# Filling an idle DMA gap with late weights and reordering the start of the last layer

## What was changed

Four of the twelve pieces of w123 are loaded into the space of the attention probabilities as soon as these are no longer read, and wout is loaded in one piece behind them; both come ahead of the later expert weights. Their maxima are taken between the experts. The last expert's hidden layer is done in two halves with the expert before it in between. The sums of g stay in six PSUM banks and are split from there, instead of being copied out first. At the start of the last layer g's first four blocks are split before the first maxima, and TensorE's loop takes `project` ahead of the `hidden` of two blocks later.

```diff
+        EARLY_W = 4
+        def w_piece(n):
+            return w_sb[:, (n // 2 + FB - EARLY_W // 2) % FB, n % 2 * 2:n % 2 * 2 + 2]
...
+        ps_g = [bank[n] for n in (3, 0, 1, 2, 4, 5)]
...
+            sp.wait_ge(summed, QUANTA)
+            for n in range(EARLY_W):
+                load_w(n)
             sp.wait_ge(slots_done, GROUPS - 1)
-            sp.dma_start(wout_a, wout_rows[:, 0:GT, :]).then_inc(wout_a_in, 16)
+            sp.dma_start(wout_sb, wout.rearrange("(b p) n -> p b n", p=P)).then_inc(wout_in, 16)
             for n in range(EARLY, 4 * EXPERTS):
...
-                if n == EARLY + 8:
-                    sp.wait_ge(h1_done, 4)
-                    sp.dma_start(wout_b, wout_rows[:, GT:FB, :]).then_inc(wout_b_in, 16)
             sp.wait_ge(mm2_done, 5)
-            for n in range(2 * FB):
...
+            for n in range(EARLY_W, 2 * FB):
+                load_w(n)
...
+            e = EXPERTS - 2
+            expert_turn(e)
+            expert_hidden(e + 1, range(0, 2))
+            expert_out(e)
+            turn_combine(4)
+            expert_hidden(e + 1, range(2, 4))
+            expert_turn(e + 1)
+            expert_out(e + 1)
...
             def hidden(g, f):
                 if isinstance(g, int) and g == 0:
-                    if f % 2:
-                        pe.wait_ge(g_raw_done, FB)
-                    pe.wait_ge(g_ready, f + 1)
-                    pe.wait_ge(cT_in_sb, 5)
+                    pe.wait_ge(g_ready, (1, 4, FB, FB, FB, FB)[f])
...
             hidden(0, 0)
-
             hidden(0, 1)
-            keep_warm(4, bank[6])
+            pe.wait_ge(h_done, 1)
+            keep_warm(3, bank[7])
             for f in range(FB):
-                hidden((f + 2) // FB, (f + 2) % FB)
                 for m in range(2):
                     project(0, 0, 3 * FB * m + 3 * f, 3)
+                hidden((f + 2) // FB, (f + 2) % FB)
...
-            greatest_w123(0)
-            greatest_w123(1)
+            for n in range(EARLY_W, EARLY_W + 3):
+                greatest_w123(n)
...
             g_high(0)
-            copy_sum(FB - 1)
-            for f in range(1, AHEAD):
-                g_high(f)
+            g_high(1)
+            copy_part(FB - 1)
+            g_high(2)
+            g_high(3)
             first(0, 0)
+            g_high(4)
+            g_high(5)
+            high(0, 0, 0)
             first(0, 1)
-            high(0, 0, 0)
-            act.wait_ge(g_raw_done, FB)
             for f in range(1, FB):
-                if f + AHEAD - 1 < FB:
-                    g_high(f + AHEAD - 1)
                 first((f + 1) // FB, (f + 1) % FB)
                 high(0, 0, f)
             first(1, 1)
```

More of the change, by code:

```diff
@@ L37 @@
 WARM = 12
-AHEAD = 3
 SCALE = DH ** -0.5
@@ L87, in soft_moe_kernel @@
         y_sb = [ring_part(512) for _ in range(4)]
-        g_raw = ring_part(FB * 384).rearrange("p (f n) -> p f n", f=FB)
         g_part = [ring_part(384) for _ in range(2)]
@@ L93, in soft_moe_kernel @@
         later[0] = (4 * EXPERTS - EARLY) * UNIT
-        wout_b = ring_part((FB - GT) * D).rearrange("p (f n) -> p f n", f=FB - GT)
         wout_hi, wout_lo = (ring_part(FB * D // 2).bitcast(F16).rearrange("p (f n) -> p f n", f=FB)
@@ L97, in soft_moe_kernel @@
         assert later[0] <= RING * UNIT
-        work = sb("work", [P, 6032])
+        X_END = 6032
+        work = sb("work", [P, X_END + (FB - GT) * D])
         place = [0]
@@ L107, in soft_moe_kernel @@
         logitT = here(2 * P)
-        place[0] = work.shape[1] - 4 * 2 * D
+        place[0] = X_END - 4 * 2 * D
         x_sb = [here(2 * D) for _ in range(4)]
@@ L120, in soft_moe_kernel @@
         h1 = here(256)
[L122 to L126, removed]
+        wout_sb = work[:, X_END - GT * D:].rearrange("p (f n) -> p f n", f=FB)
+        assert place[0] <= X_END - GT * D
         warm = sb("warm", [P, 512], F16)
@@ L189, in soft_moe_kernel, with h_bank @@
         ps_so = bank[6]
+        ps_g = [bank[n] for n in (3, 0, 1, 2, 4, 5)]
+        def h_bank(g, f, i):
+            return bank[(3, 6, 7)[i]] if isinstance(g, int) and g == f == 0 else bank[3 - 3 * (f % 2) + i]
         consts = sem("consts")
@@ L200, in soft_moe_kernel @@
         w_in = [sem(f"w_in{n}") for n in range(2 * FB)]
-        wout_a_in = sem("wout_a_in")
-        wout_b_in = sem("wout_b_in")
+        wout_in = sem("wout_in")
         s_done = sem("s_done")
@@ L260, in soft_moe_kernel @@
         g_done = sem("g_done")
-        g_raw_done = sem("g_raw_done")
         w123_step = sem("w123_step")
@@ L340, in _, with load_w @@
                 sp.dma_start(unit[n], experts[n]).then_inc(unit_in[n], 16)
-            wout_rows = wout.rearrange("(b p) n -> p b n", p=P)
+            def load_w(n):
+                f, blocks = n // 2, slice(n % 2 * 2, n % 2 * 2 + 2)
+                sp.dma_start(w_piece(n), w123[f].rearrange("p (b n) -> p b n", b=DB)[:, blocks])\
+                    .then_inc(w_in[n], 16)
+            sp.wait_ge(summed, QUANTA)
+            for n in range(EARLY_W):
+                load_w(n)
             sp.wait_ge(slots_done, GROUPS - 1)
-            sp.dma_start(wout_a, wout_rows[:, 0:GT, :]).then_inc(wout_a_in, 16)
+            sp.dma_start(wout_sb, wout.rearrange("(b p) n -> p b n", p=P)).then_inc(wout_in, 16)
             for n in range(EARLY, 4 * EXPERTS):
@@ L348, in _ @@
                 sp.dma_start(unit[n], experts[n]).then_inc(unit_in[n], 16)
-                if n == EARLY + 8:
-                    sp.wait_ge(h1_done, 4)
-                    sp.dma_start(wout_b, wout_rows[:, GT:FB, :]).then_inc(wout_b_in, 16)
             sp.wait_ge(mm2_done, 5)
-            for n in range(2 * FB):
-                f, blocks = n // 2, slice(n % 2 * 2, n % 2 * 2 + 2)
-                sp.dma_start(w_sb[:, f, blocks], w123[f].rearrange("p (b n) -> p b n", b=DB)[:, blocks])\
-                    .then_inc(w_in[n], 16)
+            for n in range(EARLY_W, 2 * FB):
+                load_w(n)
             def store(g, m):
@@ L543, in arrived, with expert_hidden @@
                     pe.wait_ge(unit_in[4 * e + i], 16)
-            def expert_hidden(e):
-                wait(pe, h1_in_sb, e - 1)
-                for b in range(DB):
+            def expert_hidden(e, blocks=range(DB)):
+                if blocks[0] == 0:
+                    wait(pe, h1_in_sb, e - 1)
+                for b in blocks:
                     if b % 2 == 0:
                         if e == 7:
-                            keep_warm(2 + b, bank[7])
+                            keep_warm(2, bank[7])
                         arrived(e, b // 2)
@@ L558, in expert_hidden @@
                         mm.then_inc(h1_half, 1)
-                mm.then_inc(h1_done, 1)
+                if b == DB - 1:
+                    mm.then_inc(h1_done, 1)
             def expert_turn(e):
@@ L577, in expert_out @@
                     if half and e == 7:
-                        turn_combine(4)
-                        keep_warm(1, bank[7])
+                        keep_warm(2, bank[7])
                     arrived(e, 2 + half)
@@ L587, in _ @@
             expert_hidden(0)
-            for e in range(EXPERTS):
+            for e in range(EXPERTS - 2):
                 expert_turn(e)
-                if e + 1 < EXPERTS:
-                    expert_hidden(e + 1)
+                expert_hidden(e + 1)
                 expert_out(e)
+            e = EXPERTS - 2
[6 more added lines that the diff above has]
+            expert_out(e + 1)
             keep_warm(4, bank[7])
@@ L611, in g_blocks @@
                     mm = pe.matmul(bank[6 + f % 2][32 * b:32 * b + 32, 0:384], slot_outT[:, b, :],
-                                   w_sb[:, f, b, :], start=True, stop=True,
+                                   w_piece(2 * f + b // 2)[:, b % 2, :], start=True, stop=True,
                                    tile_position=(0, 32 * b))
@@ L617, in g_sum @@
                 pe.wait_ge(part_in_sb, f + 1)
-                wait(pe, g_raw_done, f - 1)
-                pe.matmul(bank[f % 2][:, 0:384], sel[:, :, :].rearrange("p r s -> p (r s)"), g_part[f % 2],
+                if f == 0:
+                    pe.wait_ge(cT_in_sb, 5)
+                pe.matmul(ps_g[f][:, 0:384], sel[:, :, :].rearrange("p r s -> p (r s)"), g_part[f % 2],
                           start=True, stop=True).then_inc(g_done, 1)
@@ L624, in hidden @@
                 if isinstance(g, int) and g == 0:
-                    if f % 2:
-                        pe.wait_ge(g_raw_done, FB)
-                    pe.wait_ge(g_ready, f + 1)
-                    pe.wait_ge(cT_in_sb, 5)
+                    pe.wait_ge(g_ready, (1, 4, FB, FB, FB, FB)[f])
                 wait(pe, h_done, FB * g + f - 1)
                 for i in range(3):
-                    mm = pe.matmul(bank[3 - 3 * (f % 2) + i][:, :], g_split[:, 384 * f + P * i:384 * f + P * i + P],
+                    mm = pe.matmul(h_bank(g, f, i)[:, :], g_split[:, 384 * f + P * i:384 * f + P * i + P],
```

(73 more changed lines are left out.)

## The program it belongs to

```python
attn = softmax(q @ k.T / 8) @ v                       # chunks of 64 tokens
x = attn.reshape(4608, 512)
logits = x @ phi                                      # 32 slots
slot_in = softmax(logits, axis=0).T @ x
slot_out[e] = relu(slot_in[e] @ w1[e]) @ w2[e]        # 8 experts, 4 slots each
x = softmax(logits, axis=1) @ slot_out
h = maximum(maximum(x @ w1, x @ w2), x @ w3)          # 512 -> 768
out = h @ w_out                                       # 768 -> 512
```

## The kernel as it stood

| | |
|---|---|
| Time, median of 3 (range) | 381.56 us (381.14 to 383.2) |
| The profiled execution: time, span | 385.02 us, 383.2 us |
| TensorE busy | 357.1 us (93%) |
| VectorE busy | 224.4 us (59%) |
| ScalarE busy | 169.9 us (44%) |
| GpSimd busy | 71.2 us (19%) |
| TensorE on the chain that ended last | 61% |
| VectorE on it | 20% |
| DMA on it | 8% |
| Mean granted TensorE clock | 0.982 |

### Profiler output for the unedited kernel

How to read it: one execution, slowest core, us unless ns; L and a number is a source line. 1 busy time by engine, 2 the same in 40 slices (tenths; PEclk the granted TensorE clock), 3 DMA queues, 4 the chain that set the end, 5 groups by cost and what they waited for, 6 DMA issues and landing times.

```text
span 383.2 us, 10438 instructions
## 1 busy us (share of the span) xinstructions
PE 357.1 (93%) x4324; PEld 199.2 (52%) x4324; DVE 224.4 (59%) x406; ACT 169.9 (44%) x266; POOL 71.2 (19%) x80
## 2 busy tenths in 40 slices
PE   7588999999998789959987899999999999999997
PEld 3577787888786344423323344444444444444444
DVE  2687999999998526635776445444444444444400
ACT  1345455554645202035464544555544444455521
POOL 2000000000000100000004434433333333333310
PEclk9999999999999999987998999999999999999999
DMA  7996799999999939999500100211111111111122
GB/s 287 379 380 229 266 388 411 417 412 418 409 375 418 375 116 392 421 420 404 230 0 3 55 29 31 81 56 55 54 53 50 49 49 50 53 55 55 55 82 82
DMA packets 20793, 78.00 MB, mean 204 GB/s; under 512 B 2720, under 2 KB 2976, under 8 KB 16672
## 3 DMA queue, kind: packets, MB, share of 16 engines
q1 hardware_dynamic: 20768, 77.67, 51.8%
HBM read 68.22 MB, written 9.44 MB: 203 GB/s over the span
## 4 chain that ended last, share of the span: by engine, by line
PE 61%; DVE 20%; DMA 8%; issue 6%; ACT 3%; POOL 1%; SPq 0%; DVEq 0%; ACTq 0%; POOLq 0%
PE bank L648 34%; DMA ring<-experts 5%; DVE arena L739 3%; DVE rowmax L733 3%; DVE rowsum L712 3%; DMA arena<-kT 3%; PE pair_t L631 3%; PE pair_x L631 3%; PE pair_s L631 3%; PE pair_x L418 3%; PE pair_s L393 2%; DVE w_max L917 2%; PE pair_x L582 2%; PE pair_x L554 2%; PE pair_x L427 2%
## 5 line engine op out<-in xcount | busy, mean ns | idle before, releaser
L648 PE MATMUL bank<-ring 128*128 128x512 f16 x630 | 145.7, 381 | 3.3 <-POOL ring L1173 3.1
L648 PEld LDWEIGHTS bank<-ring 128*128 128x128 f16 x630 | 61.3, 98 | 79.9 <-issue 6.7
L1173 POOL TENSOR_TENSOR ring<-ring 128x512 f16<-128x512 f32 x54 | 62.6, 1162 | 108.9 <-ACT ring L1086 108.9
L1086 ACT CAST ring<-ring 128x512 f16<-128x512 f32 x54 | 33.2, 617 | 55.2 <-DVE ring L953 55.2
L945 DVE SCALAR_TENSOR_TENSOR ring<-pair_x,ring 128x512 f32<-128x512 f32 x27 | 18.7, 691 | 42.2 <-ACT ring L1080 42.0
L945 DVE SCALAR_TENSOR_TENSOR ring<-pair_s,ring 128x512 f32<-128x512 f32 x27 | 18.7, 691 | 41.1 <-ACT ring L1080 41.1
L393 PE MATMUL pair_s<-arena 64*64 64x64 f32 x1152 | 28.3, 224 | 5.9 <-DVE arena L739 2.8
L418 PE MATMUL pair_x<-arena 64*64 64x64 f32 x1152 | 28.8, 224 | 3.0 <-issue 2.0
L393 PEld LDWEIGHTS pair_s<-arena 64*64 64x64 f32 x1152 | 25.9, 134 | 7.8 <-issue 7.3
L418 PEld LDWEIGHTS pair_x<-arena 64*64 64x64 f32 x1152 | 26.6, 134 | 4.2 <-issue 4.2
L1093 ACT ACTIVATE ring<-bank,unscale 128x512 f32<-128x512 f32 x35 | 23.8, 683 | 10.3 <-PE bank L648 10.3
(11 more groups left out here) (136 smaller groups left out, 436.7 us busy)
## 6 DMA issues: line engine op xcount, KB each, us to landing
ring<-experts SPq DMA_DIRECT2D x29, 1024.0 KB, 9.6
arena<-qT SPq DMA_DIRECT2D x18, 512.0 KB, 5.5
arena<-kT SPq DMA_DIRECT2D x18, 512.0 KB, 6.5
arena<-v SPq DMA_DIRECT2D x18, 512.0 KB, 7.0
out<-ring SPq DMA_DIRECT2D x35, 256.0 KB, 2.0
arena<-w SPq DMA_DIRECT2D x12, 384.0 KB, 17.7
arena<-experts SPq DMA_DIRECT2D x3, 1024.0 KB, 12.8
work<-wout SPq DMA_DIRECT2D x1, 1024.0 KB, 8.8
```

Of the source, the lines that this page charges most:

```text
L648: mm = pe.matmul(bank[6 + m % 2][:, :], left, right, start=(r == 0), stop=(r == 3 * FB - 1))
L1086: act.copy(h_hi[par][:, f, :], h32[f % 2]).then_inc(hi_done, 1)
L1173: pool.tensor_tensor(h_lo[par][:, f, :], h32[f % 2], h_hi[par][:, f, :], ALU.subtract)\
```

## A guess before measuring

TensorE, nearly gapless from about 217 us, sets the end. With the start 4 us earlier and the longer steps, that stage comes 8 us later; 3.5 us for the clock makes about 11.5 us: 393 us (386 to 401).

## Measured

The kernel now needs 4.3% more time.

The changed kernel takes 397.86 us (median of 4 runs, 395.89 to 401.75) against 381.9 us before: a ratio of 1.0427, 95% interval 1.0339 to 1.0515. It is slower by 16 us.

A forecast was written before the change was run, and what follows sets the result against it.

The forecast's parts named there:

- The loop: Last layer's first round: each step waits for `project`, `hidden`, `first`, `high` and `low`, 4.7 us against about 2.5 before.
- The earlier start: Ahead of the last layer: four maxima and the copies of g leave the chain, first `project` about 4 us earlier.
- The lost clock: First round of the last layer: TensorE idles over half of each step, slower matmuls after gaps add 3.5 us.

## Afterwards

### Why the prediction was right, and which terms were too small

The prediction was 393 us (386 to 401), 11.5 us slower than before; the changed kernel took 397.86 us, 16 us slower.

The main cause is the order of issue in the first round of the last layer, the stretch in which the first group of tokens goes through its six blocks. TensorE was told to take `project` of block f (six matmuls with wout) ahead of `hidden` of block f+2 (three matmuls), while ScalarE takes `first` of block f+2 (the copy of what `hidden` made) ahead of `high` of block f+1 (the high half, from which GpSimd's `low` and the next `project` follow). Each step then waits for `project`, `hidden`, `first`, `high` and `low` in turn, where these had overlapped. Undoing TensorE's order alone in the changed kernel brought 397.86 down to 376.11 us; doing it alone in the kernel before brought 383.53 up to 404.6 us.

- **The loop, predicted as 4.7 us a step: right.** With the clock held at full by idle matmuls in TensorE's waits (their results are not read), a step took 4.62 us; with TensorE's old order it took 2.37 us. The trace of the changed kernel shows the hand-over that closes the loop:

```profile
194.72 0.69 DVE L960 SCALAR_TENSOR_TENSOR ring<-pair_t,ring 128x512 f32<-128x512 f32 x1
196.94 0.60 ACT L1081 ACTIVATE ring<-pair_t 128x512 f32<-128x512 f32 x1 [3.03 <-PE pair_x L645]
197.44 0.61 ACT L1087 CAST ring<-ring 128x512 f16<-128x512 f32 x1
```

VectorE ended the maxima of block 1 at 195.41 us, but `high` of that block (L1087) started at 197.44 us, behind a `first` (L1081) that waited for TensorE's `hidden` until 196.94 us. The Trainium skill, page TensorE: Matmul & The Clock Gate, section Architectural detail: the array is 16× 32×32, not 1× 128×128, says that ScalarE's queue is strict first-in, first-out; these 2.0 us agree. Swapping the two on ScalarE, with TensorE's order kept, gave 6.29 us for two steps and 382.74 us.

- **The earlier start, predicted as 4 us: right in what it is made of, probably too small.** The idle DMA slice was filled, and the stretch from the slot outputs' norm to the scale of g fell from 10.77 to 6.45 us, 4.3 us. In the traces the first `project` came 8.4 us earlier, because the norm itself came 4.5 us earlier too (180.48 against 185.03 us; behind the scale 0.4 us went again). But the profiled execution of before was 3.1 us over its median (385.02 against 381.9 us), and the kernel before with nothing but TensorE's order exchanged, with the same work ahead of the last layer, had its first `project` at 199.16 us instead of 203.24. Three kernels with the change's work ahead of the last layer allow an estimate: the gain in the median, corrected by how much longer or shorter the first round was in their traces (one each), leaves 6.4 us (TensorE's old order), 6.4 us (ScalarE's order swapped) and 6.9 us (idle matmuls in the waits) for the start. The changed kernel itself leaves 4.3 us that way (16 us against 20.3 us more in its trace), so the size stays open between 4 and 8 us. With TensorE's old order the change as a whole gained 2.1%, so what it was built from does pay.
- **The lost clock, predicted as 3.5 us: the right mechanism, sized too small.** The prediction took 0.7 us for each of five steps, from six matmuls that had run in 1.88 us, partly at the lower clock, and nothing for what comes behind these steps. In the changed kernel the granted clock fell from 0.97 (195 to 205 us) to 0.50 (215 to 225 us), which is 1.2 GHz; six matmuls took up to 2.72 us against 1.46, and the three of `hidden` twice as long too. Against the kernel with idle matmuls in the waits (388.61 us, clock at 1.00), this costs 4.5 us in the five steps (27.59 against 23.11 us), 1.9 us in the last one (5.26 against 3.37) and 2.0 us in the next stage (12.93 against 10.96): 8.3 us, of which 3.9 us lie where the prediction had put nothing. The Trainium skill, page TensorE: Matmul & The Clock Gate, section A second HAM failure mode: psum-queue depth-cycling, tells of another kernel whose TensorE idles briefly between groups of matmuls and swings between two clock levels. This trace agrees in the swing (0.50 from 205 to 207 us, 1.00 from 208 to 211, 0.50 from 212 to 231), with pauses of 2.52 us that come from the loop.

The sum of the traces: 8.4 us earlier start, 12.0 us for the loop with the clock held, 8.3 us for the clock, hence 11.9 us. The loop's 12.0 are five steps (23.11 against 12.88 us) and the hand-over to the next stage (3.37 against 1.64). The round of before had itself lost about 1 us to the clock: 14.52 us, against 13.52 us at full clock with TensorE's old order, so against a round at full clock the loop costs about 13 us. Between the medians the difference is 16 us and not 11.9, since the profiled execution of before was 3.1 us over its median and that of the changed kernel 1.0 us under its own; to which of the terms these 4.1 us belong the runs do not settle.

Predicted were 4 us earlier, 12 for the loop and 3.5 for the clock. In the traces the start was taken 4.4 us too small and the clock 4.8 us, with opposite signs; so the mechanism was right, and that the traces differ by nearly the predicted 11.5 us is luck. Between the medians the two did not cancel: the time came out 4.9 us over the 393 us predicted.

### What to carry to other kernels

When a flow passes through several engines that each work in order, write down for every engine which block it takes ahead of which, and follow the waits once around: two harmless-looking orders can close a loop with a period of the whole chain. A slot in the queue should go to the instruction that feeds the longest chain (`hidden`, two blocks ahead) and not to the one that ends it (`project`). Where a change opens a repeated wait on TensorE, as the 2.52 us a step here, put a range on the clock's cost, from none to all its matmuls at the lower clock, and count those behind the loop too: here 3.9 of 8.3 us came behind the five steps.

### What the runs showed of the hardware

The clock was lost without one long pause: in the trace of the changed kernel TensorE never stood still for more than 2.52 us at a time from 196.9 to 222.4 us, and yet it was granted 0.50 (1.2 GHz) from 205 to 207 us and, after a return to 1.00 (2.4 GHz) from 208 to 211 us, 0.50 again from 212 to 231 us. The second loss reached into the next stage, which runs without pauses at its start: its first twelve matmuls took 4.73 us, against 2.76 us at full clock. Eight idle matmuls in each pause of the loop, which left it 0.8 us, kept the clock at 1.00 all the way in the profiled execution. The drop was not the same each time: with ScalarE's order swapped the clock was at 0.50 from 195 to 198 us, around the first `project`, and at 1.00 from 199 us on, through pauses of 0.56 to 2.24 us. Which pattern of pauses loses the clock stays open.
